# Turning a batch's logits ahead of its turned x, in a fused attention and mixture-of-experts kernel

## The edit

In steps 5, 9 and 13 TensorE transposes the logits and their exponentials right behind `pv`, not at the end of the step, and the wait of `turnl` for the copy of the step's turned x is gone. `xt` of that step waits in turn for VectorE's copies of them (`s_d`), as both use bank 5. ScalarE makes the exponentials of the logits ahead of the second head's exponentials of the step, and VectorE copies the turned logits out behind `xnat`. In every step, VectorE now does `xnat` ahead of `gains`.

```diff
@@ xt(u), TensorE
-                if (b := turn_of(u, 5, 4, B - 1)) is not None:
+                if (b := turn_of(u, 4, 4, B - 1)) is not None:
                     pe.wait_ge(s_d, b + 1)
-                elif (b := turn_of(u, 4, 4, B - 1)) is not None:
-                    pe.wait_ge(s_lg, b + 1)
@@ turnl(b), TensorE
                 pe.wait_ge(s_lg, b + 1)
                 pe.wait_ge(s_dT, b + 1)
-                pe.wait_ge(s_xts, min(NP * b + NP + 1, NU))
@@ TensorE's steps
                 if step >= 1:
                     pv(step - 1)
+                if (b := turn_of(step, 5, 4, B - 1)) is not None:
+                    turnl(b)
                 if step < NU:
                     tr(2 * step + 1)
...
                 if (g := turn_of(step, 0, 2, NG)) is not None:
                     gqk(g)
-                if (b := turn_of(step, 5, 4, B - 1)) is not None:
-                    turnl(b)
@@ ScalarE's steps
                 if step >= 1:
                     evac(2 * step - 1)
+                if (b := turn_of(step, 5, 4, B - 1)) is not None:
+                    dexp(b)
                 if step < NU:
                     exp(2 * step + 1)
                 if (g := turn_of(step, 2, 2, NG)) is not None:
                     gpa(g)
                 if (g := turn_of(step, 1, 2, NG)) is not None:
                     gexp(g)
-                if (b := turn_of(step, 5, 4, B - 1)) is not None:
-                    dexp(b)
@@ VectorE's steps
+                if step >= 1:
+                    xnat(step - 1)
+                if (b := turn_of(step, 5, 4, B - 1)) is not None:
+                    spread(b)
                 if step < NU:
                     gains(step)
-                if step >= 1:
-                    xnat(step - 1)
...
                 if (g := turn_of(step, 0, 2, NG)) is not None:
                     gmax(g)
-                if (b := turn_of(step, 5, 4, B - 1)) is not None:
-                    spread(b)
```

## What the kernel has to compute

```python
# attention: batch 4, heads 8, 512 local + 32 global tokens, head size 64, window 32
k_all, v_all = concat([k_g, k_l]), concat([v_g, v_l])
out_g = softmax(q_g @ k_all.T / 8) @ v_all            # global queries see all
a_l = softmax(concat([q_l @ k_g.T / 8, masked(q_l @ k_l.T / 8)]))
out_l = a_l @ v_all                                   # local ones see +-32 and the global keys
x = concat([out_g, out_l]) -> (B*S, H*D) = (4*544, 512)
# soft mixture of experts: 8 experts x 4 slots
logits = x @ phi                                      # 32 slots
d = exp(logits - logits.max(0)); d /= d.sum(0)        # over all tokens
slot_input = d.T @ x
slot_out[e] = relu(slot_input[e] @ w1[e]) @ w2[e]
c = exp(logits - logits.max(1)); c /= c.sum(1)        # over the slots
x = c @ slot_out
# then a dense pair of layers
y = relu(x @ w_in) ** 2 @ w_out
```

## The kernel as it stood

| what | value |
|---|---|
| time, median of 3 runs | 421.64 us (421.57 to 422.85) |
| the profiled execution | 418.92 us, span 417.1 us |
| PE (TensorE) busy | 372.4 us (89%) |
| DVE (VectorE) busy | 199.4 us (48%) |
| ACT (ScalarE) busy | 179.6 us (43%) |
| main DMA queue | 71.51 MB, 46.5% of 16 engines' span |
| chain that ended last | PE 70%, SPq 7%, DVE 7%, DMA 7%, issue 4%, ACT 4% |

### One profiled run, no edit

One profiled execution on the slowest core, in us unless ns is written; L12 is line 12 of the kernel. 1 busy time (PEld: TensorE's weight loads), 2 busy tenths in 40 slices (PEclk: granted clock), 3 DMA queues, 4 the chain that ended last, 5 costly groups with the idle time before them and its releaser, 6 DMA issues.

```text
span 417.1 us, 9470 instructions
## 1 busy us (share of the span) xinstructions
PE 372.4 (89%) x3937; PEld 274.3 (66%) x3937; DVE 199.4 (48%) x431; ACT 179.6 (43%) x512; POOL 17.6 (4%) x39
## 2 busy tenths in 40 slices
PE   2699879868979769997698999999999999999996
PEld 1376557545756633333486888888888888888885
DVE  0366537545655554531578353535344343434443
ACT  1686527544753211010777334343434343434332
POOL 2100100000010000001111000000000000000000
PEclk9999989999999988999699999999999999999999
DMA  7959965993994998999920010100001010100001
GB/s 218 396 201 376 376 248 209 360 395 127 384 374 150 319 401 295 401 387 387 386 85 0 2 50 2 50 0 27 26 0 52 0 53 0 50 2 25 28 7 69
DMA packets 29674, 72.11 MB, mean 173 GB/s; under 512 B 4544, under 2 KB 4800, under 8 KB 29632
## 3 DMA queue, kind: packets, MB, share of 16 engines
q1 hardware_dynamic: 29632, 71.51, 46.5%
HBM read 67.04 MB, written 4.46 MB: 171 GB/s over the span
## 4 chain that ended last, share of the span: by engine, by line
PE 70%; SPq 7%; DVE 7%; DMA 7%; issue 4%; ACT 4%; POOL 0%; DVEq 0%; ACTq 0%
PE bank L611 14%; PE bank L612 14%; PE bank L613 14%; PE bank L327 5%; SPq L252 4%; PE bank L350 4%; PE bank L337 4%; PE bank L587 4%; DMA w_raw<-w_out 3%; PE bank L397 3%; DMA q_sb<-qT 3%; PE bank L321 2%; ACT w_hi L703 2%; DVE w_lo L197 2%; PE bank L435 1%
## 5 line engine op out<-in xcount | busy, mean ns | idle before, releaser
L611 PE MATMUL bank<-w_hi,h_hi 128*128 128x512 f32 x272 | 107.8, 396 | 1.8 <-DVE h_lo L982 1.8
L612 PE MATMUL bank<-w_lo,h_hi 128*128 128x512 f32 x272 | 106.5, 392 | 0.0
L613 PE MATMUL bank<-w_hi,h_lo 128*128 128x512 f32 x272 | 106.3, 391 | 0.0
L729 ACT ACTIVATE relu_sb<-bank 128x512 f32<-128x512 f32 (+1 forms) x72 | 41.3, 573 | 106.2 <-PE bank L587 106.2
L980 DVE CAST h_hi<-sq_sb 128x512 fp32r<-128x512 f32 (+1 forms) x72 | 29.6, 412 | 102.4 <-ACT sq_sb L733 102.4
L611 PEld LDWEIGHTS bank<-w_hi,h_hi 128*128 128x128 f32 x272 | 51.3, 189 | 11.1 <-DVE h_lo L982 2.9
L613 PEld LDWEIGHTS bank<-w_hi,h_lo 128*128 128x128 f32 x272 | 51.3, 188 | 11.2
L612 PEld LDWEIGHTS bank<-w_lo,h_hi 128*128 128x128 f32 x272 | 51.7, 190 | 8.1
L631 ACT ACTIVATE p_sb<-bank,stat 128x128 f32<-128x128 f32 x128 | 45.8, 385 | 8.9 <-DVE stat L754 8.9
L982 DVE TENSOR_TENSOR h_lo<-sq_sb,h_hi 128x512 fp32r<-128x512 f32 (+1 forms) x72 | 47.8, 663 | 2.5
L733 ACT ACTIVATE sq_sb<-relu_sb 128x512 f32<-128x512 f32 (+1 forms) x72 | 43.8, 608 | 2.9 <-DVE h_lo L982 0.6
(11 more groups left out here) (135 smaller groups left out, 341.2 us busy)
## 6 DMA issues: line engine op xcount, KB each, us to landing
w<-w SPq DMA_DIRECT2D x11, 2048.0 KB, 13.0
v_sb<-v SPq DMA_DIRECT2D x16, 896.0 KB, 7.1
w<-w SPq DMA_DIRECT2D x20, 512.0 KB, 11.4
k_sb<-kT SPq DMA_DIRECT2D x16, 336.0 KB, 6.9
y<-y_sb SPq DMA_DIRECT2D x17, 256.0 KB, 2.0
q_sb<-qT SPq DMA_DIRECT2D x16, 256.0 KB, 7.2
w_in<-w_in SPq DMA_DIRECT2D x4, 1024.0 KB, 14.5
w_raw<-w_out SPq DMA_DIRECT2D x4, 1024.0 KB, 14.4
```

The lines of the kernel that those rows point to most:

```text
L611: pe.matmul(y[:], hh, wh, start=(f == 0), stop=False, skip_group_check=True)
L612: pe.matmul(y[:], hh, wl, start=False, stop=False, skip_group_check=True)
L613: ins = pe.matmul(y[:], hl, wh, start=False, stop=(f == 15), skip_group_check=True)
L729: act.activation(relu_sb[j % 2][:, 0:2 * w], bank[4 + j % 3][:, 0:2 * w], ACT.Relu).then_inc(s_relu, 1)
```

## Measured

The edit saved 0.72% of the run time.

The changed kernel took 417.12 us (median), the one before 421.79 us in the same sessions. The medians are 4.7 us apart, but they also hold each kernel's slow executions (those over 1.5% above its fastest), and the ratios in this text leave these out. The ratio is 0.9928, with a 95% interval of 0.9905 to 0.995. That is 0.72%, or 3.0 us of 421.8 (2.1 to 4.0 us).

What follows compares the result with a forecast made beforehand. Up to about 200 us a dependent chain, mainly TensorE's matmuls, was taken to bound the kernel. Three batches at 1.4 us gave 4.2 us, less 0.6 for ScalarE, leaving 3.6: 418.1 us, range 416.4 to 421.2.

Steps and rivals of the forecast that it cites:

- The main cause: Attention: slot products wait needlessly for the turned x's copy, starting 1.82 us after it; the change lets them follow x's transposes.
- the attention's chain: Up to about 200 us: dependent work with TensorE's matmuls as main member, with stretches waiting for VectorE.
- VectorE's new order of reciprocals and scaling: Every step: scaling value products ahead of the reciprocals moves some 0.4 us of work about; given nothing.
- The saving a batch: Attention, three batches: 1.82 us less 0.42 us for the turning, 1.4 us a batch, 4.2 us in all.
- The first batch: Attention: taken to be like the two batches shown, so the saving counts three times.
- The deduction for ScalarE: Attention: stopping for the logits ends the second head's work some 2 us later, mostly hidden; 0.6 us off for three batches.
- TensorE's stand in the value products: Second batch: TensorE stands 1.82 us, until 88.12, with nothing visible to wait for; hides most of ScalarE's delay.
- Nearly all of it arrives: From attention to the kernel's end: loads released by TensorE start earlier, so nearly all of the 3.6 us is kept.

## Review

### Why the prediction was right, and which terms were off

The forecast was 418.1 us and faster; measured were 417.12 us and a ratio of 0.9928 (0.9905 to 0.995), 3.0 us, where 3.6 were forecast from 421.7.

**The main cause is as forecast.** Before, TensorE's slot products of a batch stood behind VectorE's copy of the turned x, then the turning of the logits and exponentials, then VectorE's copies of those: 1.84 us from the end of x's transposes (90.31) to the slot products (92.15). With the change they start as x's transposes end (88.98 and 88.99 us). One of these waits was put back: with the slot products made to wait for the copy of x, and all else as changed, they stood for 0.83, 1.09 and 0.83 us in the three batches, the kernel took 421.1 us and the ratio went from 0.9928 to 0.9978 (0.9933 to 1.0023). The two intervals overlap a little. The rest of the saving, from the turning and its copies, is seen in the traces and was not undone by itself. The forecast let the attention's chain run to about 200 us, through TensorE with waits for VectorE; its last slot products start at 149.69 us and it also holds a load of queries of 11.0 us, but no term hung on this. VectorE's new order of reciprocals and scaling, given nothing in the forecast, is worth nothing that can be measured: with its old order the ratio was 0.9926.

**The saving a batch was taken too small.** The forecast took 1.82 us a batch and subtracted 0.42 us for the turning in its new place, for 1.4 us a batch and 4.2 in all. Measured in the traced pair were 1.78, 1.64 and 1.63 us, 5.05 in all. Among other matmuls the two transposes cost less than in front of a wait: from the end of the value products to the slot products are 88.99 - 87.08 = 1.91 us, against 90.31 - 88.61 = 1.70 for the same work without the turning, so about 0.2 us. The first batch was assumed to be like the two others, and with 1.78 us it was nearly so.

**The deduction for ScalarE is not borne out.** The forecast took off 0.6 us because ScalarE stops for the logits and makes the second head's exponentials late. The hold is real, 4.74 us in the second batch. But the exponentials behind it followed one another every 0.35 us, and the last copy was done at 85.70 us, before the value products ended at 87.08. The forecast hid the delay behind TensorE's stand in the value products; even without it the turning would end at 85.87 us, an estimate from these rows, behind that copy. With ScalarE's old order the stretch from the logits to the slot products was 6.81 us, the changed kernel's own. The ratio was then 0.9904 (0.986 to 0.9948), which neither shows nor excludes a cost of this size.

**A loss in the attention was not foreseen.** Of 5.05 us in the batches, 3.0 reached the last batch's logits in the traced pair. A stand of 1.72 us inside later value products, 124.81 to 126.53, took most of the difference; in the kernel before those products ran in one piece, 1.31 us. What ends these stands can be read from the traces: each of the 39 of over 0.3 us in six traces ended 1.20 to 1.61 us after a packet of the instruction queue landed. Counted from the stand before it, the packet landed after 6.67 us with the change and after 6.56 without, but TensorE was at these value products after 5.81 us in place of 7.52. So it stood for what the change had saved. One of the three traced kernels with the whole saving had no stand there, as its packet landed after 4.24 us. The Trainium skill, page "Runtime: NRT & Kernel Launch", section "Instruction fetch mechanics", has each engine fetch its instructions in 16 KiB blocks by a DMA queue of its own, and calls the cost of crossing into the next block mostly hidden. The traces agree on the blocks (31 packets, 0.51 MB) and not on the cost: the kernel after stands for 8.6 us inside value products and 1.8 inside scores. No kernel here moved a packet alone, so this cause rests on the times.

**The sum came out near in part by luck.** The saving was too small by 0.85 us and the deduction took off 0.6 us that the trace doesn't show, and against these 1.45 us stands the loss of 1.83 us, which the forecast did not have.

**"Nearly all of it arrives" holds for what is left at the last logits, with a spread that was not stated.** Many executions gave 3.0 us, and 3.0 us were left there in the traced pair. The saved time does travel through the load stream, as loads are released by TensorE's progress: the queries' load behind the second batch was issued at 103.24 us against 106.30, and queries took 11.0 us to land in both. Behind the attention it also depends on the granted clock. In the profiled execution after, the clock was down, the first expert products came 1.4 us late for their lead, the loads ran dry (34 GB/s from 156 to 160 us), and of 3.0 us only 0.4 reached the end. A second trace of the unchanged kernel showed the same drop and dry queue (114 GB/s), and the changed kernel with VectorE's old order kept the high clock and had a span of 415.2 us. The stretch from the last logits to the splitting of w_out took 55.0, 55.0 and 56.3 us in three traces with the high clock on the slots' inputs and 56.8 to 57.6 in three with the low one. The Trainium skill, page "TensorE: Matmul & The Clock Gate", part 1, says that an idle TensorE is at half rate and that activity releases it; the traces agree as to the levels (0.50 granted, eight matmuls in 1.93 us in place of 1.09) and that the drop comes where TensorE waits much: it was busy for 2.0 to 3.1 us of the 4 ahead of the stretch in which the clock began to fall. Why one execution has the drop longer than another wasn't tried.

### What to carry to other kernels

When several results are turned through one bank, put first the one that the next large work needs, and look at which wait the chain ends on. Here not an operation but the order of three in one step held 1.8 us, three times. What is saved on such a chain can be lost again at a place that does not move with it: here TensorE came to an instruction packet sooner than the packet. A hold on an engine off the chain costs only what outlasts the engine on it, so read when its last result is needed before taking anything off for it. And cut a trace of both kernels at fixed points: one profiled pair was 0.4 us apart where many executions gave 3.0, and the cut showed which stretch the difference had gone into.

### What was not expected of the hardware

The transposes in a run of other matmuls cost about 0.2 us a pair, against 0.42 us between two waits. TensorE's stands in the middle of independent value or score products, 0.35 to 3.17 us each and five to eight in a trace, are as large as the change. They are listed as "issue", and each ended 1.20 to 1.61 us after a 16 KB packet of the instruction queue landed. And the clock behind the attention goes with the time from the last logits to w_out, 55.0 to 56.3 us where it was high on the slots' inputs and 56.8 to 57.6 where it was low. Those matmuls release the next loads.
